# Placing attention's score maxima with VectorE through a mask, rotary on VectorE, and products with V in groups of two key tiles

## What was changed

The maxima no longer go through ScalarE and two DMAs: VectorE multiplies the transposed maxima, broadcast over five rows, with a 0/1 mask and writes five rows of `q_max` (against five rows of ones in `k_one`). Rotary of all pairs is on VectorE, half a pair per head, behind the row maxima and ahead of the placing. The products with V of a head are issued in groups: key tiles 0 and 1 behind scores 3, tiles 2 and 3 behind the next head's scores 0, tile 4 behind its scores 1. Most of the clearing at the start moves from VectorE to GpSimd, and VectorE's first rotary stands behind it.

```diff
--- before.py
+++ after.py
...
@@ -90,6 +89,7 @@
         x_lo = [sb(f"x_lo{j}", [P, KC, UNIT], F32R) for j in range(2)]
...
         g_raw = sb("g_raw", [P, 2, UNIT])
+        tile_mask = g_raw[0:TILES, :, :].rearrange("p a n -> p (a n)")[:, 0:PADDED].rearrange("p (t n) -> p t n", t=TILES)
...
-        q_max = [sb(f"q_max{j}", [P, SEQ], F32R, one_stack) for j in range(4)]
+        q_max = [sb(f"q_max{j}", [P, PADDED], F32R, one_stack) for j in range(4)]
...
@@ -187,9 +185,9 @@
         def other(a):
             return slice((1 - a) * HD, (2 - a) * HD)
-        def one_row(a):
-
-            return slice(HD, HD + 1) if a == 0 else slice(0, 1)
+        def max_rows(a):
+
+            return slice(HD, HD + TILES) if a == 0 else slice(0, TILES)
...
@@ -304,8 +295,6 @@
                     fetch_sums(h - 1)
                 if h >= 0 and h % 2 == 0 and h // 2 + 1 < PAIRS:
                     load_v(h // 2 + 1)
-                if h + 1 < NHEADS:
-                    place_maxima(h + 1)
                 if h + PREPARED < NHEADS:
...
@@ -368,14 +357,19 @@
             nc.gpsimd.affine_select(out=ident[:, :], in_=ident[:, :], compare_op=ALU.not_equal, fill=1.0,
                                     base=0, pattern=[[-1, P]], channel_multiplier=1).then_inc(zeroed, 1)
...
+            nc.gpsimd.memset(tile_mask, 0.0).then_inc(pool_chain, 1)
+            pool.wait_ge(pool_chain, 2)
+            nc.gpsimd.affine_select(out=tile_mask, in_=tile_mask, compare_op=ALU.not_equal, fill=1.0,
+                                    base=0, pattern=[[-1, TILES], [0, P]], channel_multiplier=1).then_inc(pool_chain, 1)
+            for j in range(4):
+                nc.gpsimd.memset(k_one[j][:, :].bitcast(F32), 0.0)
+                nc.gpsimd.memset(q_max[j][:, :].bitcast(F32), 0.0)
+                nc.gpsimd.memset(k_hl[j][:, SEQ:PADDED].bitcast(F32), 0.0)
+                nc.gpsimd.memset(q_hh[j][:, SEQ:PADDED].bitcast(F32), 0.0).then_inc(cleared, 1)
+            for j in range(2):
+                for a in range(2):
+                    nc.gpsimd.memset(v_one[j][:, a, 0:FULL, (1 - a) * HD:(2 - a) * HD], 1.0)
+                nc.gpsimd.memset(v_one[j][:, :, FULL, :], 0.0).then_inc(cleared, 1)
             def normalise(pair):
                 par = pair % 2
...
@@ -440,13 +425,13 @@
                 if t == 0:
                     pe.wait_ge(k_copied[h % 4], h // 4 * 16 + 16)
                 slot = slot_halves(slot_of("S", h, t))
-                keys, rows = slice(t * P, (t + 1) * P), slice(0, HD + 1 if h % 2 == 0 else P)
+                keys, rows = slice(t * P, (t + 1) * P), slice(0, HD + TILES if h % 2 == 0 else P)
                 for b in range(2):
                     nc.tensor.matmul(slot[:, b, :], k_hl[h % 4][:, keys], q_hh[h % 4][:, b * HALF:(b + 1) * HALF],
                                      start=True, stop=False)
                 if t == 0:
                     pe.wait_ge(q_lo_done, h + 1)
-                    pe.wait_ge(row_in[h % 4], h // 4 * 32 + 32)
+                    pe.wait_ge(row_done, h + 1)
                 for b in range(2):
                     last = nc.tensor.matmul(slot[:, b, :], k_one[h % 4][rows, keys],
                                             q_max[h % 4][rows, b * HALF:(b + 1) * HALF], start=False, stop=True)
@@ -469,11 +454,16 @@
             for h in range(-2, NHEADS):
                 now, ahead = h >= 0, 0 <= h + 1 < NHEADS
                 for t in range(TILES):
-                    g = h * TILES + t - PV_LAG
                     if now:
                         scores(h, t)
-                    if now and g >= 0:
-                        probs_v(g)
+                    if t == 0 and h >= 1:
+                        probs_v(h * TILES - 3)
+                        probs_v(h * TILES - 2)
+                    if t == 1 and h >= 1:
+                        probs_v(h * TILES - 1)
+                    if t == 3 and now:
+                        probs_v(h * TILES)
+                        probs_v(h * TILES + 1)
                     if ahead and t < 2:
                         near_scores(h + 1, 2 * t + 1)
                         near_scores(h + 1, 2 * t + 2)
@@ -533,6 +523,7 @@
                     first_product(m + 1, 0, 0, 0)
                 second_product(m, u, FC - 1)
+            probs_v(NHEADS * TILES - 3)
             probs_v(NHEADS * TILES - 2)
             first_product(0, 0, 0, 0)
             probs_v(NHEADS * TILES - 1)
...
@@ -614,8 +593,6 @@
                         exp(h, t)
                     if t == 1 and h >= 1:
                         copy_pv(h - 1)
-                    if t == 2 and 0 <= h + 1 < NHEADS:
-                        row(h + 1)
...
@@ -681,41 +658,27 @@
         @block.vector
         def _(dve):
...
+            def rope(t, pair):
+                par, at = pair % 2, pair * 4 + (2 if t == "k" else 4)
+                dve.wait_ge(loaded[t][par], (pair // 2 + 1) * 80)
+                nc.vector.tensor_tensor(turned[t][par][:, :], turned[t][par][:, :], sin_sb[:, :], ALU.mult).then_inc(dve_chain, 1)
+                nc.vector.tensor_tensor(raw[t][par][:, :], raw[t][par][:, :], cos_sb[:, :], ALU.mult).then_inc(dve_chain, 1)
+                dve.wait_ge(dve_chain, at)
+                nc.vector.tensor_tensor(raw[t][par][:, :], raw[t][par][:, :], turned[t][par][:, :],
+                                        ALU.add).then_inc(k_roped if t == "k" else q_roped, 1)
             def row_max(h, t):
                 dve.wait_ge(m_ready, h * TILES + t + 1)
                 nc.vector.tensor_reduce(neg_max[h % 2][:, t:t + 1], slot_halves(slot_of("M", h, t)), AX.XY, ALU.max,
                                         negate=True).then_inc(max_done, 1)
+            def place_maxima(h):
+
+                dve.wait_ge(r_ready, h + 1)
+                rows = slot_of("R", h)[0:TILES, 0:1, 0:P].broadcast_to([TILES, TILES, P])
+                nc.vector.tensor_tensor(q_max[h % 4][max_rows(h % 2), :].rearrange("p (t n) -> p t n", t=TILES), rows,
+                                        tile_mask, ALU.mult).then_inc(row_done, 1)
+
             def keys_lo(h):
                 dve.wait_ge(k_hi_done, h + 1)
                 nc.vector.tensor_tensor(k_hl[h % 4][other(h % 2), 0:SEQ], raw["k"][h // 2 % 2][own(h % 2), :],
@@ -724,7 +687,7 @@
             def queries_lo(h):
                 dve.wait_ge(q_hi_done, h + 1)
                 nc.vector.scalar_tensor_tensor(
-                    out=q_max[h % 4][own(h % 2), :], in0=raw["q"][h // 2 % 2][own(h % 2), :], scalar=HD ** -0.5,
+                    out=q_max[h % 4][own(h % 2), 0:SEQ], in0=raw["q"][h // 2 % 2][own(h % 2), :], scalar=HD ** -0.5,
                     in1=q_hh[h % 4][own(h % 2), 0:SEQ].bitcast(F32), op0=ALU.mult, op1=ALU.subtract).then_inc(q_lo_done, 1)
             def invert(pair):
@@ -745,14 +708,28 @@
                     nc.vector.tensor_tensor(x_lo[par][:, c, :], x_raw[:, c, :], x_hi[par][:, c, :].bitcast(F32),
                                             ALU.subtract).then_inc(x_lo_done, 1)
+            for j in range(4):
+                dve.wait_ge(cleared, j + 1)
+                last = nc.vector.memset(k_one[j][max_rows(j % 2), :].bitcast(F32), 1.0)
+            last.then_inc(pads_set, 1)
+            for j in range(2):
+                dve.wait_ge(cleared, 5 + j)
+                for a in range(2):
+                    last = nc.vector.memset(v_one[j][0:TAIL, a, FULL, (1 - a) * HD:(2 - a) * HD], 1.0)
+            last.then_inc(v_ready_to_load, 1)
             dve.wait_ge(consts_in, 32)
             for t in "kq":
-                rope_first(t)
-            dve.wait_ge(pads_set, 1)
+                rope(t, 0)
             for h in range(-PREPARED, NHEADS):
-                for t in range(1, TILES):
-                    if 0 <= h + 1 < NHEADS:
+                if 0 <= h + 1 < NHEADS:
+                    for t in range(1, TILES):
                         row_max(h + 1, t)
+                if 0 <= h and h // 2 + 2 < PAIRS:
+                    rope("kq"[h % 2], h // 2 + 2)
+                if 0 <= h + 1 < NHEADS:
+                    place_maxima(h + 1)
+                if -2 <= h < 0:
+                    rope("kq"[h % 2], 1)
                 if h in early_x:
                     cut_x(0, 0, 0, early_x[h])
                 if h in early_w:
```

More of the change, by code:

```diff
@@ L41 @@
 PROBS = 5
-PV_LAG = 2
 PREPARED = 3
@@ L112, in program @@
         neg_max = [sb(f"neg_max{j}", [P, TILES], stack=one_stack) for j in range(2)]
-        max_rows = [sb(f"max_rows{j}", [P, P], F32R, one_stack) for j in range(2)]
         pv_sb = [sb(f"pv_sb{j}", [P, SEQ], stack=one_stack) for j in range(4)]
@@ L126, in program @@
         v_ready_to_load = sem("v_ready_to_load")
+        cleared = sem("cleared")
         pads_set = sem("pads_set")
@@ L132, in program @@
         q_roped = sem("q_roped")
-        first_roped = sem("first_roped")
         k_hi_done = sem("k_hi_done")
@@ L139, in program @@
         q_copied = [sem(f"q_copied{j}") for j in range(4)]
```

(6 more changed lines are left out.)

## The computation

```python
q_rot, k_rot = (rotate(q), rotate(k))      # x1*cos - x2*sin, x1*sin + x2*cos
scores = scale * np.matmul(q_rot, k_rot.transpose(0, 1, 3, 2))
scores = scores - np.max(scores, axis=-1, keepdims=True)
attn = np.exp(scores)
attn = attn / (np.sum(attn, axis=-1, keepdims=True) + 1e-09)
x = np.matmul(attn, v)                     # then (B * S, H * D)
h = x @ moe_w_in;  x = (h - np.tanh(h)) @ moe_w_out
h = x @ moe2_w_in; x = (h * (1.0 / (1.0 + np.exp(-1.702 * h)))) @ moe2_w_out
```

## Where the time went without the edit

| | |
|---|---|
| median of 3 runs | 1200.87 us (1200.31 to 1201.25) |
| the profiled execution | 1200.76 us, span 1198.9 us |
| PE (TensorE) busy | 1116.5 us, 93% |
| DVE (VectorE) busy | 486.7 us, 41% |
| ACT (ScalarE) busy | 434.4 us, 36% |
| POOL (GpSimd) busy | 182.8 us, 15% |
| mean granted TensorE clock | 0.984 of full |

### Its profile

The page is one execution under the profiler, slowest core; times in us unless marked ns, Lnnn a source line. Parts: engine busy times, 40 slices in busy tenths (PEclk is TensorE's granted clock), DMA queues, the critical chain, the costliest instruction groups (busy, mean ns, idle before and its releaser), DMA issues.

```text
span 1198.9 us, 15185 instructions
## 1 busy us (share of the span) xinstructions
PE 1116.5 (93%) x5952; PEld 1027.7 (86%) x5952; DVE 486.7 (41%) x781; ACT 434.4 (36%) x779; POOL 182.8 (15%) x128
## 2 busy tenths in 40 slices
PE   1998897688789999999999999999999999999998
PEld 1776775577678999999999999999999999999997
DVE  8555454456553552333332333346432232333322
ACT  1554553345545442223222232345322222323222
POOL 4545643365351100000000000000000000000000
PEclk9999998899989999999999999999999999999999
DMA  6354355535531530000000000034100000000000
GB/s 168 90 131 128 101 141 159 126 109 135 148 105 51 170 124 27 28 27 27 27 2 27 27 27 27 27 114 129 47 2 26 27 27 27 27 27 1 27 1 27
DMA packets 80134, 79.92 MB, mean 67 GB/s; under 512 B 31296, under 2 KB 57024, under 8 KB 80064
## 3 DMA queue, kind: packets, MB, share of 16 engines
q1 hardware_dynamic: 80064, 78.96, 23.1%
HBM read 55.12 MB, written 14.23 MB: 58 GB/s over the span
## 4 chain that ended last, share of the span: by engine, by line
PE 79%; SPq 8%; DVE 6%; DMA 2%; issue 2%; ACT 2%; ACTq 0%; DVEq 0%
PE PS L499 33%; PE PS L517 17%; PE PS L514 17%; PE PS L463 7%; SPq L205 3%; PE PS L451 2%; DMA q_max<-max_rows 2%; PE PS L428 2%; DVE q_max L726 2%; PE PS L445 2%; DVE neg_max L716 1%; SPq L252 1%; SPq L202 1%; DVE k_hl L721 1%; SPq L229 1%
## 5 line engine op out<-in xcount | busy, mean ns | idle before, releaser
L499 PE MATMUL PS<-x_hi,w_parts 128*128 128x384 f32 x1536 | 423.2, 336 | 0.0
L499 PEld LDWEIGHTS PS<-x_hi,w_parts 128*128 128x128 f32 x1536 | 280.5, 188 | 4.3
L770 DVE TENSOR_TENSOR g_raw<-PS,act_t 128x384 f32<-128x384 f32 x192 | 107.1, 558 | 400.0 <-ACT act_t L638 202.0
L499 PE MATMUL PS<-x_lo,w_parts 128*128 128x384 f32 x768 | 257.2, 335 | 0.0
L514 PE MATMUL PS<-g_hi,w_parts 128*128 128x384 f32 x768 | 210.4, 334 | 0.8 <-DVE g_lo L775 0.8
L517 PE MATMUL PS<-w_parts,g_hi 128*128 128x512 f32 x576 | 195.1, 393 | 1.0 <-DVE y_sb L784 0.8
L463 PE MATMUL PS<-probs,v_one 128*128 128x288 f32 x640 | 189.6, 420 | 0.3 <-ACT pv_sb L559 0.3
L551 ACT ACTIVATE probs<-PS 128x576 f32<-128x576 f32 x160 | 104.0, 650 | 156.7 <-PE PS L451 153.4
L775 DVE TENSOR_TENSOR g_lo<-g_raw,g_hi 128x384 fp32r<-128x384 f32 x192 | 107.9, 562 | 113.7 <-ACT g_hi L645 113.7
L716 DVE TENSOR_REDUCE neg_max<-PS 128x1 f32<-128x576 f32 x160 | 114.6, 751 | 82.7 <-PE PS L428 82.0
L499 PEld LDWEIGHTS PS<-x_lo,w_parts 128*128 128x128 f32 x768 | 144.1, 188 | 4.2
(11 more groups left out here) (59 smaller groups left out, 822.8 us busy)
## 6 DMA issues: line engine op xcount, KB each, us to landing
x_raw<-x_scratch SPq DMA_DIRECT2D x12, 768.0 KB, 4.5
raw_w<-moe_w_in_dram SPq DMA_DIRECT2D x32, 256.0 KB, 3.0
raw_w<-moe_w_out_dram SPq DMA_DIRECT2D x32, 256.0 KB, 3.4
raw_k<-k_dram SPq DMA_DIRECT2D x16, 288.0 KB, 3.5
turned_k<-k_dram SPq DMA_DIRECT2D x64, 72.0 KB, 3.2
raw_q<-q_dram SPq DMA_DIRECT2D x16, 288.0 KB, 3.6
turned_q<-q_dram SPq DMA_DIRECT2D x64, 72.0 KB, 3.4
k_one<-k_hl SPq DMA_DIRECT2D x32, 144.0 KB, 2.4
```

The source lines that it names most:

```text
L499: last = nc.tensor.matmul(h_banks[j % 2], w_parts[j][:, w, c * P:(c + 1) * P], x[par][:, c, :], start=(c == 0 and w == 0 and x is x_hi), s ...
L770: nc.vector.tensor_tensor(g_raw[:, j % 2, :], h_banks[j % 2], act_t[:, j % 2, :], ALU.subtract if m == 0 else ALU.mult).then_inc(g_done, 1)
```

## Expected

In the attention stage TensorE, busy most of the time, waits on DMA-placed maxima; VectorE becomes the second limit. Sum for 31 heads: -49 - 12 + 31 x 0.8 = -36 us, giving 1,165 us, range 1,145 to 1,188.

## Timing with the edit

Faster: a run takes 3.1% less time than it did.

The changed kernel takes 1164.16 us (median of 4 runs, 1163.51 to 1165.83) beside 1201.06 before (median of 4): ratio 0.9688, 95% interval 0.9662 to 0.9713, 37 us faster.

The account below looks back on a forecast made before the run.

Parts of the forecast that it names:

- The wait for the DMAs: Attention stage: second half of the scores waits 49.4 us for maxima placed by the sync engine's queue; nearly all goes.
- Slow matmuls behind those waits: Attention stage: after such a wait four products with V take 2.08 us instead of 1.13; perhaps 12 us go.
- The transpose of the maxima: Each head, behind the last maximum: with products with V moved away, it waits about 0.6 us per head.
- A further 0.2 to 0.6 us per head: Behind the transpose: 3.0 us of TensorE work cover 3.0 us of rotary and placing, nothing to spare; 0.2 to 0.6 added.
- VectorE was put at 8.4 us of TensorE's 8.6 per head: Attention stage, per head: VectorE at some 8.4 of TensorE's 8.6 us at full clock, so it becomes the second limit.
- The rotary: VectorE gets three operations of about 0.73 us per head; GpSimd's rotary, which had stretched VectorE's work, goes.
- The start: Start of the kernel: changes little; no size given.
- The case named for the other side: Attention stage: stretched rotary ahead of placing keeps maxima late every head, stalls over 2 us, low clock: 1,215 us; slower 0.10.

## Review

### Why the prediction was right

The kernel became 37 us faster, from 1201.06 to 1164.16 us; 1165 was predicted. The main cause is that the maxima of the scores no longer travel through ScalarE and two DMAs. TensorE had waited 49.4 us for them and waits no more. With the placing on VectorE alone (and the clearing at the start that goes with it) the kernel took 1158.8 us, 42 less than before, which is more than the whole change gives. With the rotary on VectorE too, and the products with V still in single tiles as before, it took 1147.8, another 11 us less. The grouping of the products then takes 16 us back. The M tiles below are the approximate scores whose row maxima VectorE takes; single tiles means one product with V behind each tile of scores, as before.

- The wait for the DMAs was predicted to go, 49 us. It went, all 49.4. But it was not shown to be only the queue's order: when ScalarE's queue issued the same DMAs right behind the copy, 22.8 us of the wait stayed, and the kernel took 1206.5 us. Issuing took ScalarE 1.2 us per head, and TensorE's waits for slots held by row maxima grew from 6.5 to 38.3 us. Taking the DMAs out pays where issuing them earlier from a busy engine does not; placing them earlier in the sync queue's own order was not tried.
- Slow matmuls behind those waits were put at 12 us. TensorE's busy time fell by 11.3 us, from 1116.5 to 1105.2, and the granted clock from 90 us to the end of the stage rose from between 0.92 and 0.94 to 1.00. It goes with the waits: with the placing alone the busy time was already 1105.8 us. Not each wait had cost clock. Four products took 2.08 us behind one of 2.15 us, at a clock of 0.61 between 116 and 120 us, and 1.13 us behind one of 2.48.
- The transpose of the maxima was predicted to wait 0.6 us per head once no product with V stood ahead of it. It waits 0.8, 25.2 us in total against 1.2 before; with the products back in single tiles the wait is 1.2 us and the kernel takes 1147.8. So the step is right, and a little too small: 31 x 0.6 would be 19 us, and 24.0 came on top.
- A further 0.2 to 0.6 us per head were put behind the transpose, where 3.0 us of rotary and placing stand under 3.0 us of TensorE work. That wait, 6 to 19 us in the sum, hardly exists: 1.7 us in two waits of the whole stage. Rotary and placing did take 3.06 us (104.02 to 107.08), and the M tile needed them at 107.35. The two terms together came to 25 us and measured 26 (24.0 more for the transpose, 1.7 for the placing), because one was too large by what the other lacked. That the sum is so close to the measured time is luck in this part.
- VectorE was put at 8.4 us of TensorE's 8.6 per head, numbers that stand in no row. Between 90 and 150 us of the changed kernel it is 7.9 (47.65 / 6.0) of TensorE's 9.2 (55.04 / 6.0), so it is less close to being the limit than was reckoned.
- The rotary was counted as a load on VectorE with a benefit that had no price. It is a gain on balance: alone it made the kernel 1186.8 us, and beside the placing, with single tiles, 1147.8 instead of 1158.8. VectorE does not have less to do by it: from the kernel with the placing alone its busy time grows from 520.5 to 553.5 us, since three operations of 0.75 us per head are more than the cuts of keys and queries get back (1154 to 784 and 1232 to 787 ns). What counts is where the time lies. The cuts stand ahead of row maxima that TensorE waits for, and these waits fall from 25.0 to 11.3 us; the rotary fills the time in which VectorE had waited for the transpose (18.2 us, now 1.9).
- The start was said to change little. The first product with the placed maxima starts at 24.4 us instead of 30.8, the next ones at 29.9 instead of 33.8. The first queries' rotary on VectorE is no longer stretched by GpSimd's, and no DMA follows; with the placing but the rotary left on GpSimd the first one starts at 26.7 with groups and 28.9 with single tiles. Of this, 1.8 us are in the 49.4 already, and 2.2 are a shorter wait for the first copy of the queries' high part, which no term of the sum had; the 1.7 us of waits for the placing nearly cancel them.
- The case named for the other side, a rotary stretched by GpSimd's normalisation that makes the placing late, does occur: with the products in single tiles and the first weight loads of the MLP spread over more heads, one rotary operation took 1.97 us, and TensorE waited 1.31 us behind it. It happens in a few heads, not in each: five waits of that kernel between 150 and 260 us, two in the whole stage of the changed one.

The transpose's 24 us more than pay for the 16 us that the groups cost; 9 us of the difference are waits that the single tiles have and the groups do not. But filling that one wait was not enough. Moving the last product ahead of the transpose removed it (1.4 us left) and gave nothing: 1167.1 us, with short stops at the third and fourth M tile instead, which show as 15.6 us more of busy time for the same work. With ScalarE making the high part of the queries earlier as well, it was 1163.1 us; there VectorE stood idle for 1.52 us in the head looked at, while two products ran ahead of the first M tiles, and then had four reductions in a row with no product to cover them. And TensorE saves nothing by grouping: from the transpose to the next head's first scores it takes 3.37 us with groups and 3.38 with single tiles. What these runs leave open is whether another arrangement in groups would reach the 1147.8 us of single tiles.

### What to carry to other kernels

A small reshuffle inside a chain that every step waits for can be worth doing on a compute engine that already holds the data, even at 0.8 us of a busy engine: here it took out the queue, the way through it and the slow clock behind the waits. Where one engine must reduce each tile before its buffer comes free, spread the independent work evenly between the tiles, and judge a wait by moving it: one that is removed and gives no time was only the last of several. Look for what replaced it in busy time too, since stops inside a record count as busy. An operation whose input is ready early belongs in the gap of a round trip, as the rotary does here; put behind the placing it cost 12 us.

### What was not expected of the hardware

- A record's duration can grow with no time lost: a pair of score products shows 0.63 us behind a product with V and 0.43 behind scores, yet the same run of work takes 3.37 and 3.38 us in either order.
- Two placing DMAs take their issuing engine 0.62 and 0.53 us, as long as an exponential of 128 x 576 (0.65 us) each, or nearly.
- VectorE's operations on two SBUF operands went from 0.75 to 1.8 us and more beside GpSimd, while reductions from PSUM stayed at 0.75 us. So moving 2.2 us of work per head from GpSimd to VectorE made VectorE busier by 33 us in all and the kernel 11 us faster.
